# Attention with scores turned before the exponential, row sums from a ones column, and results kept by token until the FFN

## The chip, the cores and the metric

The kernel runs on one core of a Trainium2 chip. The metric is the device time of one execution in microseconds. The core has TensorE (PE; its weight loads are listed apart as PEld), VectorE (DVE), ScalarE (ACT), GpSimd (POOL) and the DMA queues, which SyncE (SP), POOL and ACT issue to.

## The reference

Three steps follow each other: attention over 4 batches, 8 heads, 576 tokens and 64 columns a head; a dense FFN over the 2304 tokens; and a top-1 mixture of 8 experts.

```
scores = q @ k.T / 8
thresh = max(scores, axis=-1) - tau
scores = where(scores >= thresh, scores, -1e9)
attn   = exp(scores - max(scores));  attn /= sum(attn) + 1e-9
x      = (attn @ v)  -> [2304, 512]
h = x @ w_in;  x = (h - tanh(h)) @ w_out          # 512 -> 2048 -> 512
e = argmax(x @ w_gate);  out = gate * eom * relu(x @ w1[e]) @ w2[e]   # 512 -> 1024 -> 512
```

## The kernel before

**Attention.** A pair is two heads. An iteration (8 of them) takes two pairs in 9 groups: four groups of pair 0, one with both pairs' 64-row tails (the fifth, `g == NK`), four of pair 1. A group has two tiles of 128 query rows by 576 keys (`a` = 0 and 1). All engines run written-out instruction streams that wait on semaphores; nothing is scheduled by a compiler. For group g TensorE issues `scores` of tile 0, four transposes of the group before, `scores` of tile 1, `times_v` of group g−2, then the rest of the transposes. A score tile is two halves of two (in the fifth group four) matmuls with 288 columns, into a pair of PSUM banks that each tile has alone. `row_max` reads the tile from PSUM, `threshold` makes the mask's threshold and the exponential's bias from it, ScalarE's `exponentials` writes the exponential of the raw scores to `prob`, and `mask` multiplies it by (score >= threshold), its accumulator giving the row sum. So the score banks are held until `mask` is done. Then TensorE transposes `prob` (eight blocks of 128 and a tail block) and the inverse row sums that `spread_inverse` wrote across a tile, ScalarE copies both out of PSUM, and `times_v` has V as its stationary operand, 64 columns wide: two heads sit in the two column halves of the array and give the result turned, channels on partitions. VectorE's `normalise` multiplies by the turned inverse and fills `xpair`, which SP stores once a pair.

Alongside, POOL splits q, k and w_in into a rounded part and a rest (`split_qk`, `split_win`), with f32r operands for the matmuls; attention's transposes and `times_v` are plain f32, and each f32 matmul that is no transpose appears twice in the trace.

**FFN.** Six blocks of 384 tokens. `load_x` brings a block's turned x twice; POOL's `split_x` makes the rest `x_lo`. In a block TensorE runs 16 steps: `hidden(f)`, 12 matmuls of 384 columns, then `down(f-2)`, 9 matmuls of 512 columns. In some steps the gate work of the block before is added: `transpose_y` (four transposes), `logits` (four f32 matmuls) and `ranks`. ScalarE does `tanh`, VectorE three passes of 384 columns a step.

**Experts.** Rows are scattered by expert, gathered in tiles of 128, and run through two products with weights that are loaded and split as they come.

Of the kernel before, what the change touches and what calls it, by code (L numbers as in the profile page):

```python
# [27 lines left out]
def build(nc, qk, v_main, v_tail, tau, w_in, w_out, w_gates, w_experts, out):  # L28
# [9 lines left out]
    P = 128  # L38
# [3 lines left out]
    TAIL = HD  # L42
# [38 lines left out]
    x_dram = nc.dram_tensor("x_t", [BATCHES, PER_BATCH, P, SEQ], f32, kind="Internal").ap()  # L81
    routed = nc.dram_tensor("routed", [E * REGION, ROW], f32, kind="Internal").ap()

    with ExitStack() as whole:
# [18 lines left out]
        tok = sb("tok", [P, BT])  # L103
        counts = sb("counts", [P, BT + 1, E], bf16)
        table = sb("table", [1, 256], i32)

# [14 lines left out]
        vm = [sb1(f"vm{s}", [P, 2, NK, HD]) for s in range(2)]  # L121

        vt = [sb1(f"vt{s}", [P, 2, 2, HD]) for s in range(2)]
        prob = [sb1(f"prob{r}", [P, 2 * SEQ]) for r in range(3)]
        spread = sb1("spread", [P, 2 * P])
        probt = [sb1(f"probt{r}", [P, 2, NK * P]) for r in range(3)]
        tailt = [sb1(f"tailt{r}", [P, 3 * P]) for r in range(3)]
        xpair = [sb1(f"xpair{s}", [P, SEQ]) for s in range(2)]
        win_raw = [sb1(f"win_raw{s}", [P, WCH]) for s in range(2)]
        tau_sb = sb1("tau_sb", [P, 1])  # L130
        cmul, cadd = sb1("cmul", [P, 2]), sb1("cadd", [P, 2])
        rowmax_sb, thr = sb1("rowmax_sb", [P, 2]), sb1("thr", [P, 2, 2])
        rowsum, rowsum_eps, rinv = sb1("rowsum", [P, 2]), sb1("rowsum_eps", [P, 2]), sb1("rinv", [P, 2])
# [15 lines left out]
        yt = [sb2(f"yt{s}", [P, DC, P]) for s in range(2)]  # L149
# [14 lines left out]
        t_cmp, s_cmp, s_sel = sb2("t_cmp", [1, E, TOKENS // P]), sb2("s_cmp", [1, SLOTS, E]), sb2("s_sel", [1, SLOTS, E])  # L164
        l_cmp, l_sel = sb2("l_cmp", [1, SLOTS, E - 2]), sb2("l_sel", [1, SLOTS, E - 2])
        s_load, s_exp, s_before, s_row, s_tmp = (sb2(n, [1, SLOTS]) for n in ("s_load", "s_exp", "s_before", "s_row", "s_tmp"))
# [22 lines left out]
        pt = [psum[:, 4 + a, :] for a in range(2)]  # L189
        tl, ot = psum[:, 6, :], psum[:, 7, :]  # L190
# [12 lines left out]
        scores_ready, max_ready, thr_ready, exp_ready, prob_ready = sem("scores_ready"), sem("max_ready"), sem("thr_ready"), sem("exp_ready"), sem("prob_ready")  # L203
        eps_ready, rinv_ready, spread_ready = sem("eps_ready"), sem("rinv_ready"), sem("spread_ready")
        transposed, copied, pv_ready, norm_ready, x_stored = sem("transposed"), sem("copied"), sem("pv_ready"), sem("norm_ready"), sems("x_stored", 2)
        phase1_done = sem("phase1_done")
        x_loaded, xhi_loaded, x_split = sems("x_loaded", 2), sems("xhi_loaded", 2), sem("x_split")
# [24 lines left out]
        def tiles(g):  # L232

            if g < NK:
                return [(0, 0, g), (0, 1, g)]
            if g == NK:
                return [(0, None, NK), (1, None, NK)]
            return [(1, 0, g - NK - 1), (1, 1, g - NK - 1)]
# [8 lines left out]
        def q_stationary(s, a, t):  # L247
            if t < NK:
                o = t * P if a == 0 else KW + TAIL + t * P
            else:  # L250
                o = NK * P if a == 0 else SEQ
            return qst[s][:, o:o + P]

# [8 lines left out]
        LAST_OF_PAIR = (NK, GROUPS - 1)  # L262

        def load_x(engine, into, k, loaded):

            for n in range(2):
                t = k % 3 * TB + n * (TB // 2)
                engine.dma_start(into[:, :, n * (TB // 2):(n + 1) * (TB // 2)],
                                 x_dram[k // 3 * 2 + t // SEQ].rearrange("c p n -> p c n")[:, :, t % SEQ:t % SEQ + TB // 2]).then_inc(loaded, 16)
# [3 lines left out]
        def _(sp):  # L273
# [4 lines left out]
            def load_v(s, p):  # L278
                sp.dma_start(vm[s][:, :, :, :], v_main[p].rearrange("k (a c d) -> k a c d", a=2, d=HD)).then_inc(v_loaded[s], 16)
                for h in range(2):  # L280
                    sp.dma_start(vt[s][h * HD:h * HD + HD, :, h, :], v_tail[p].rearrange("k (a d) -> k a d", a=2)).then_inc(v_loaded[s], 16)
# [14 lines left out]
            def stores(it, more):  # L296
                for s in range(2):
                    if more:
                        sp.wait_ge(qklo_ready[s], 2 * it + 2)
                        load_qk(s, 2 * it + 2 + s)  # L300
                        sp.wait_ge(winlo_ready, 2 * it + s + 1)
                        load_win(s, 2 * it + 2 + s)
                for s in range(2):
                    done = GROUPS * it + LAST_OF_PAIR[s] + 1
                    if more:
                        sp.wait_ge(pv_ready, done)
                        load_v(s, 2 * it + 2 + s)
                    sp.wait_ge(norm_ready, done)
                    sp.dma_start(x_pairs[2 * it + s], xpair[s][:, :]).then_inc(x_stored[s], 16)

            x_pairs = x_dram.rearrange("b c p n -> (b c) p n")
# [3 lines left out]
            for s in range(2):  # L315
                sp.wait_ge(x_stored[s], 16 * (ITERS // BATCHES))
            load_x(sp, x_lo[0].bitcast(f32), 0, x_loaded[0])
            stores(ITERS - 1, False)

            sp.wait_ge(norm_ready, GROUPS * ITERS)  # L320
            for f in range(2):
                sp.dma_start(wout_raw[f], w_out[:, f * D:f * D + D]).then_inc(woutraw_loaded[f], 16)
# [4 lines left out]
            for s in range(2):  # L327
                sp.wait_ge(x_stored[s], 16 * ITERS)
            sp.sem_inc(phase1_done, 1)

            load_x(sp, x_lo[1].bitcast(f32), 1, x_loaded[1])
# [14 lines left out]
            for k in range(2, BLOCKS):  # L346
                sp.wait_ge(h_ready, FC * (k - 1))
                load_x(sp, x_lo[k % 2].bitcast(f32), k, x_loaded[k % 2])
# [28 lines left out]
        def _(pool):  # L377
            def load_qk_hi(it, s):

                p = 2 * it + s  # L380
                if not isinstance(it, int):

                    pool.wait_ge(scores_ready, TILES * (it - 1) + 2 * LAST_OF_PAIR[s] + (1 if s == 0 else 2))
                pool.dma_start(qst[s][:, :].rearrange("p (a n) -> p a n", a=2)[:, :, 0:SEQ],
# [3 lines left out]
            def split_q(it, s):  # L388
# [3 lines left out]
                for a in range(2):  # L392
                    for o in (0, HALF):
                        q_low = qst[s][HD:P, a * KW + o:a * KW + o + HALF]
                        last = pool.tensor_tensor(q_low, raw[s][HD:P, a * SEQ + o:a * SEQ + o + HALF], q_low, ALU.subtract)
                last.then_inc(qklo_ready[s], 1)
# [37 lines left out]
            PHASE1_CONST = 3 + 1 + 2 + 4 + 3 + 1  # L434
# [9 lines left out]
            for s in range(2):  # L444
                pool.memset(qst[s][:, SEQ:SEQ + TAIL].bitcast(f32), 0.0).then_inc(step_const, 1)
            for h in range(2):
                pool.wait_ge(step_const, 6 + 2 * h)
                for s in range(2):
                    pool.memset(vt[s][h * HD:h * HD + HD, :, 1 - h, :], 0.0).then_inc(step_const, 1)
            pool.wait_ge(step_const, 10)  # L450

            pool.memset(cmul[:, 0:1], 1.0).then_inc(step_const, 1)
            pool.memset(cmul[:, 1:2], -SCALE).then_inc(step_const, 1)
            pool.memset(cadd[:, 1:2], 0.0).then_inc(step_const, 1)
# [4 lines left out]
            pool.tensor_scalar(cadd[:, 0:1], tau_sb[:, :], -1.0 / SCALE, None, ALU.mult).then_inc(step_const, 1)  # L459
# [14 lines left out]
            pool.iota(tok[:, :], pattern=[[P, BT]], base=0, channel_multiplier=1,  # L474
                      allow_small_or_imprecise_dtypes=True).then_inc(const_ready, 1)
# [9 lines left out]
            def split_x(k):  # L485

                wait(pool, h_ready, FC * (k - 1))
                load_x(pool, x_hi[k % 2], k, xhi_loaded[k % 2])
                pool.wait_ge(x_loaded[k % 2], 32 * (k // 2) + 32)
                pool.wait_ge(xhi_loaded[k % 2], 32 * (k // 2) + 32)  # L490
                for c in range(DC):
                    last = pool.tensor_tensor(x_lo[k % 2][:, c, :], x_lo[k % 2][:, c, :], x_hi[k % 2][:, c, :], ALU.subtract)
                last.then_inc(x_split, 1)

            for s in range(2):
                pool.wait_ge(x_stored[s], 16 * (ITERS // BATCHES))
            split_x(0)


            pool.wait_ge(phase1_done, 1)  # L500
            split_x(1)
# [3 lines left out]
            pool.wait_ge(step_const, PHASE1_CONST + 1)  # L505
# [15 lines left out]
            for k in range(BLOCKS):  # L521
                if k >= 1:
                    scatter_rows(k - 1)
                if k + 2 < BLOCKS:
                    split_x(k + 2)
# [78 lines left out]
        def _(pe):  # L604

            def scores(it, g, a):

                s, head, t = tiles(g)[a]
# [734 lines left out]
```

## Time and profile before

| | |
|---|---|
| time, median of 3 runs | 1094.75 us (1093.13 to 1095.3) |
| profiled execution | 1098.47 us, of which the span is 1096.9 us |
| granted TensorE clock, mean over the span | 0.981 |
| attention | from 15 to 339 us of the span |
| FFN, six blocks | 339 to about 766 us |
| routing and experts | to 1096.9 us |
| busy share of the span | PE 92%, PEld 80%, DVE 52%, POOL 37%, ACT 30% |

Times in the rows further down count from the span's start. Busy times of a PE are modelled and overlap, so the rate of a stream is read from the distance of its starts. A row's last part says what ended the idle time in front of it.

### The profile page before, as it was taken

To read this page: it belongs to the slowest core of one execution; us is meant where nothing else is said; L and a number is where in the kernel's file an instruction comes from. 1 tells how busy PE (TensorE), PEld (TensorE's weight loads), DVE (VectorE), ACT (ScalarE), POOL (GpSimd) and SP (SyncE) were. 2 spreads that over 40 slices of the span, in tenths; PEclk is the share of its full clock that TensorE was granted. 3 is DMA by queue.
4 is the path that set the end of the run, shared out by engine and by line. 5 is a ranking of instruction groups with operands and counts; after the bars stand their busy time and mean duration, and the time that the engine had idled before them with its cause. 6 is when DMAs were issued, how large, how long until landed. Compare 5 with 4: busy or idle time off the path is not lost.

```text
span 1096.9 us, 21564 instructions
## 1 busy us (share of the span) xinstructions
PE 1009.1 (92%) x6617; PEld 875.6 (80%) x6618; DVE 573.8 (52%) x1495; ACT 333.6 (30%) x621; POOL 401.8 (37%) x409
## 2 busy tenths in 40 slices
PE   3998998988989999999999999999399999999994
PEld 2887887877878989889899898898278888888783
DVE  3999999999996533433434424343422222323221
ACT  2666666656663111111121111211022222222220
POOL 5546355354442010030110301002577574756640
PEclk9999999999999999999999999999599999999998
DMA  7575556556534250030110300003799878787510
GB/s 227 184 232 178 159 189 201 168 166 203 157 91 117 78 163 1 1 87 1 60 27 0 86 0 17 12 1 134 241 367 325 279 242 279 233 260 253 191 79 19
DMA packets 60928, 156.51 MB, mean 143 GB/s; under 512 B 10590, under 2 KB 22878, under 8 KB 56800
## 3 DMA queue, kind: packets, MB, share of 16 engines
q1 hardware_dynamic: 34688, 74.51, 21.6%
q0 software_dynamic: 23184, 76.05, 21.3%
q10 hardware_dynamic: 3024, 5.53, 1.6%
q8 instruction: 20, 0.33, 0.1%
q14 instruction: 12, 0.10, 0.0%
HBM read 139.78 MB, written 17.59 MB: 143 GB/s over the span
## 4 chain that ended last, share of the span: by engine, by line
PE 56%; DVE 19%; issue 10%; DMA 9%; POOL 2%; POOLq 2%; ACT 0%; SPq 0%; DVEq 0%; ACTq 0%
PE psum L713 18%; PE psum L721 17%; DVE prob L1027 7%; DMA w_sb<-w_experts 7%; PE psum L855 6%; PE psum L835 5%; DVE rowmax_sb L1016 4%; PE psum L619 3%; DVE thr L1021 2%; PE psum L662 2%; PE psum L630 2%; PE psum L766 1%; DVE spread L1044 1%; POOLq L569 1%; POOL w_sb L542 1%
## 5 line engine op out<-in xcount | busy, mean ns | idle before, releaser
L542 POOL TENSOR_TENSOR w_sb<-w_raw,w_sb 128x1024 f32 (+1 forms) x64 | 150.9, 2385 | 89.0 <-DMA w_sb<-w_experts 89.0
L1116 DVE TENSOR_TENSOR g<-psum,tanh 128x384 f32<-128x384 f32 x96 | 53.4, 557 | 231.4 <-ACT tanh L920 231.2
L886 ACT ACTIVATE prob<-psum,thr 128x576 f32<-128x576 f32 x144 | 106.7, 741 | 135.8 <-DVE thr L1021 135.8
L619 PE MATMUL psum<-klo,qst 128*128 128x288 f32 x320 | 105.6, 346 | 41.6 <-DVE prob L1027 26.3
L920 ACT ACTIVATE tanh<-psum 128x384 f32<-128x384 f32 x96 | 47.2, 492 | 292.3 <-PE psum L713 292.3
L713 PE MATMUL psum<-x_hi,win_hi 128*128 128x384 f32 x384 | 132.6, 345 | 1.0 <-DVE g L1116 1.0
L713 PE MATMUL psum<-x_hi,win_lo 128*128 128x384 f32 x384 | 129.2, 337 | 0.0
L713 PE MATMUL psum<-x_lo,win_hi 128*128 128x384 f32 x384 | 129.0, 336 | 0.0
L518 POOL DMA_INDIRECT routed<-rows,slot x18 | 18.8, 1045 | 294.7 <-DVE slot L1186 291.0
L835 PE MATMUL psum<-w_sb,xt_hi 128*128 x368 | 119.8, 407 | 2.3 <-DVE xt_lo L1262 2.3
L855 PE MATMUL psum<-w_sb,ht_hi 128*128 x368 | 115.6, 395 | 4.2 <-DVE ht_lo L1268 4.2
L1027 DVE SCALAR_TENSOR_TENSOR prob<-psum,thr,prob 128x576 f32<-128x576 f32 x144 | 116.4, 808 | 0.4
L1016 DVE TENSOR_REDUCE rowmax_sb<-psum 128x1 f32<-128x576 f32 x144 | 108.3, 752 | 15.0 <-PE psum L619 15.0
L721 PE MATMUL psum<-wout_hi,g_lo 128*128 128x512 f32 x288 | 114.0, 396 | 0.0
L721 PE MATMUL psum<-wout_lo,g_hi 128*128 128x512 f32 x288 | 113.6, 395 | 0.0
L721 PE MATMUL psum<-wout_hi,g_hi 128*128 128x512 f32 x288 | 112.6, 391 | 0.9 <-DVE g_lo L1121 0.6
L619 PEld LDWEIGHTS psum<-klo,qst 128*128 128x128 f32 x320 | 62.3, 195 | 52.2 <-DVE prob L1027 35.0
L630 PE MATMUL psum<-ident,prob 128*128 128x128 f32 x576 | 92.0, 283 | 0.5 <-ACT probt L895 0.5
L619 PE MATMUL psum<-khi,qst 128*128 128x288 f32 x320 | 91.6, 302 | 0.0
L835 PEld LDWEIGHTS psum<-w_sb,xt_hi 128*128 128x128 f32 x368 | 68.8, 192 | 18.0 <-issue 3.0
L662 PE MATMUL psum<-probt,vm 128*64 128x128 f32 (+1 forms) x1280 | 81.9, 272 | 0.5 <-ACT tailt L898 0.5
L855 PEld LDWEIGHTS psum<-w_sb,ht_hi 128*128 128x128 f32 x368 | 67.6, 188 | 17.9 <-issue 4.9
(147 smaller groups left out, 1834.0 us busy)
## 6 DMA issues: line engine op xcount, KB each, us to landing
w_raw<-w_experts SPq DMA_DIRECT2D x64, 512.0 KB, 5.0
w_sb<-w_experts POOLq DMA_DIRECT2D x32, 1024.0 KB, 9.1
raw<-qk SPq DMA_DIRECT2D x16, 640.0 KB, 4.8
khi<-qk POOLq DMA_DIRECT2D x16, 640.0 KB, 5.3
qst<-qk POOLq DMA_DIRECT2D x16, 576.0 KB, 4.4
xr<-routed ACTq DMA_DIRECT2D x21, 257.0 KB, 6.0
raw<-qk SPq DMA_DIRECT2D x16, 288.0 KB, 4.0
x_t<-xpair SPq DMA_DIRECT2D x16, 288.0 KB, 2.2
```

Of the source, the lines that this page charges most:

```text
L542: pool.tensor_tensor(w_sb[:, columns(o + EW, CH)], raw_part[:, n * CH:n * CH + CH], w_sb[:, columns(o, CH)], ALU.subtract).then_inc(wlo_re ...
L619: last = pe.matmul(score[a][:, half, :], q_stationary(s, h, t), k[:, h, o:o + HALF], start=j == 0, stop=j == len(terms) - 1)
L630: last = pe.transpose(pt[a][:, k * P:k * P + P], prob[g % 3][:, o + k * P:o + k * P + P], ident[:, :])
L662: last = pe.matmul(ot[a * HD:a * HD + HD, out_at:out_at + width], st, mv, start=k == 0, stop=k == NK)
L713: last = pe.matmul(hps[f % 2], w[:, o:o + P], x[:, c, :], start=c == 0 and n == 0, stop=c == DC - 1 and n == 2)
L721: last = pe.matmul(yps[j], g[f % 4][:, t], w[:, f * D:f * D + D], start=f == 0 and n == 0, stop=f == FC - 1 and n == 2)
L835: last = pe.matmul(h3[b], x[:, c * P:c * P + P], w_sb[:, bass.ds(o + lo, BANK)], start=c == 0 and n == 0, stop=c == DC - 1 and n == 2)
L855: last = pe.matmul(y3, h[:, f * P:f * P + P], w_sb[:, bass.ds(o + lo, D)], start=f == 0 and n == 0, stop=f == EC - 1 and n == 2)
L886: act.activation(two(prob[g % 3][:, a * SEQ:a * SEQ + SEQ]), score[a], ACT.Exp, bias=thr[:, a, 1:2], scale=SCALE).then_inc(exp_ready, 1)
L1016: dve.tensor_reduce(rowmax_sb[:, a:a + 1], score[a], AX.XY, ALU.max).then_inc(max_ready, 1)
L1027: dve.scalar_tensor_tensor(tile, score[a], thr[:, a, 0:1], tile, ALU.is_ge, ALU.mult, accum_out=rowsum[:, a:a + 1]).then_inc(prob_ready, 1)
L1116: dve.tensor_tensor(g_sb[f % 2][:, :], hps[f % 2], tanh_sb[f % 2][:, :], ALU.subtract).then_inc(g_ready, 1)
```

## The change

**Scores by shift.** `row_max` writes the negated maximum; ScalarE's `shift` adds it to the scores and writes `shifted_sb`, which frees the score banks. TensorE transposes the shifted scores, four blocks (`u` = 0) and five (`u` = 1), into banks 4 to 6. ScalarE takes the exponential from there to `probt`, and VectorE's `mask` compares the turned shifted scores with a constant (`floor` = −8 tau). The copies, the thresholds and the inverse's transposes are gone.

**Row sums by TensorE, results by token.** V has a column of ones beside each head's 64 columns. `times_v` now has the turned probabilities as its stationary operand (128 by 128) and V with its ones as the moving one: one matmul with the tails of both heads (130 columns), then eight with 65. In the fifth group the widths are 260 and 130. Its column 65 is the row sum. `normalise` runs three groups later, by token, and each group is stored by itself.

**Turning in the FFN.** `x_dram` holds tokens on partitions. SP loads 128 tokens at a time; TensorE turns them (`turn_x`, four transposes) at steps 9, 11 and 13 of the block before, ScalarE writes the rounded part (`x_high`) and VectorE the rest (`x_low`), both from PSUM. POOL's `split_x` and its loads are gone. The first block's three tiles are turned at attention's end.

The core of the diff:

```diff
-                pe.wait_ge(prob_ready, TILES * it + 2 * g + a + 1)
-                wait(pe, copied, 3 * (G - 1) + a + 1)
-                for k in range(NK):
-                    last = pe.transpose(pt[a][:, k * P:k * P + P], prob[g % 3][:, o + k * P:o + k * P + P], ident[:, :])
+                pe.wait_ge(shifted, 2 * G + u + 1)
+                wait(pe, masked, 2 * (G - 1) + u + 1)
+                for at, o in ([(k * P, k * P) for k in range(NK)] if u == 0 else
+                              [(NK * P + k * P, SEQ + TAIL + k * P) for k in range(NK)] + [(2 * NK * P, NK * P)]):
+                    last = pe.transpose(pt_all[:, at:at + P], shifted_sb[g % 3][:, o:o + P], ident[:, :])
                 last.then_inc(transposed, 1)
...
+                pe.wait_ge(masked, 2 * G + 2)
                 wait(pe, norm_ready, G)
...
-                            last = pe.matmul(ot[a * HD:a * HD + HD, out_at:out_at + width], st, mv, start=k == 0, stop=k == NK)
+                pe.matmul(out_at(g), p[:, 2 * NK * P:2 * SEQ], tails, start=True, stop=False)
+                for a in range(2):
+                    for k in range(NK):
+                        values = vm[:, :, a, k, :] if g == NK else vm[:, s, a, k, :]
+                        o = (a * NK + k) * P
+                        last = pe.matmul(out_at(g)[:, a * w:(a + 1) * w], p[:, o:o + P], values, start=False, stop=(a, k) == (1, NK - 1))
                 last.then_inc(pv_ready, 1)
...
                 scores(it, g, 1)
+                if g >= 1 or not start:
+                    transposes(*before(it, g, 1), 1)
                 if g >= 2 or not start:
                     times_v(*before(it, g, 2))
-                if g >= 1 or not start:
-                    transposes(*before(it, g, 1), 1)
-                if g >= 1 or not start:
-                    transposes_tail(*before(it, g, 1))
...
+            def next_x(k, j):
+
+                wait(pe, yt_copied, BT * (k - 1))
+                pe.wait_ge(x_split, BT * k + j)
+                turn_x(k, j, tps)
...
+                act.activation(two(shifted_sb[g % 3][:, a * SEQ:a * SEQ + SEQ]), score[a], ACT.Identity,
+                               bias=negmax[:, a:a + 1]).then_inc(shifted, 1)
...
+                act.activation(probt[g % 3][:, UNIT[u]], pt_all[:, UNIT[u]], ACT.Exp, scale=SCALE).then_inc(exp_ready, 1)
...
+                if done:
+                    sum_eps(*before(it, g, 3))
                 row_max(it, g, 0)
-                if old:
-                    sum_eps(*before(it, g, 1))
-                threshold(it, g, 0)
-                if old:
-                    inverse(*before(it, g, 1))
+                if done:
+                    inverse(*before(it, g, 3))
+                if done:
+                    normalise(*before(it, g, 3))
+                if old:
+                    mask(*before(it, g, 1), 0)
                 row_max(it, g, 1)
                 if old:
-                    spread_inverse(*before(it, g, 1))
-                threshold(it, g, 1)
-                mask(it, g, 0)
-                if g >= 2 or not start:
-                    normalise(*before(it, g, 2))
-                mask(it, g, 1)
+                    mask(*before(it, g, 1), 1)
...
+                for g in range(GROUPS):
+                    sp.wait_ge(norm_ready, GROUPS * it + g + 1)
+                    sp.dma_start(x_dram[it][g], xn[g % 3][:, :, :].rearrange("p a d -> p (a d)")).then_inc(x_stored[g % 3], 16)
```

TensorE's order in attention's loop, from the last score matmul of a group to the first of the next, before. `prob` is the masked exponential, `spread` the inverse row sums across a tile, `probt` and `tailt` the turned copies, `x4` a run of four.

```order
L619 MATMUL psum<-khi,qst 128x288
L647 REGISTER_ALU
L662 MATMUL psum<-probt,vm 64x128 x8
L662 MATMUL psum<-tailt,vt 64x128 x2
L229 REGISTER_ALU
L630 MATMUL psum<-ident,prob 128x128 x4
L636 REGISTER_ALU
L229 REGISTER_ALU
L638 MATMUL psum<-ident,prob 128x128
L640 MATMUL psum<-ident,spread 128x128
L229 REGISTER_ALU
L619 MATMUL psum<-klo,qst 128x288
```

The same place in the change:

```order
L625 MATMUL psum<-khi,qst 128x288
L632 REGISTER_ALU
L233 REGISTER_ALU
L636 MATMUL psum<-ident,shifted 128x128 x5
L651 MATMUL psum<-vt,probt 128x130
L656 MATMUL psum<-vm,probt 128x65 x8
L233 REGISTER_ALU
L625 MATMUL psum<-klo,qst 128x288
```

The second transposes moved ahead of `times_v`, the inverse's transpose went, and the output of `times_v` went from 64 by 128 to 128 by 65.

VectorE's order over one group, from its first row maximum to the next group's, before:

```order
L1016 TENSOR_REDUCE rowmax_sb<-psum 128x1
L1032 TENSOR_SCALAR rowsum_eps<-rowsum 128x2
L1021 SCALAR_TENSOR_TENSOR thr<-cmul,rowmax_sb,cadd 128x2
L1036 RECIPROCAL rinv<-rowsum_eps 128x2
L1016 TENSOR_REDUCE rowmax_sb<-psum 128x1
L1044 COPY spread<-rinv 128x128
L1021 SCALAR_TENSOR_TENSOR thr<-cmul,rowmax_sb,cadd 128x2
L1027 SCALAR_TENSOR_TENSOR prob,rowsum<-psum,thr,prob 128x576
L1057 TENSOR_TENSOR xpair<-psum,tailt 128x128
L1027 SCALAR_TENSOR_TENSOR prob,rowsum<-psum,thr,prob 128x576
L1016 TENSOR_REDUCE rowmax_sb<-psum 128x1
```

And in the change:

```order
L1026 TENSOR_REDUCE negmax<-psum 128x1
L1049 RECIPROCAL rinv<-rowsum_eps 128x2
L1056 TENSOR_TENSOR xn<-psum,rinv 128x128
L1032 SCALAR_TENSOR_TENSOR probt<-psum,floor,probt 128x512
L1026 TENSOR_REDUCE negmax<-psum 128x1
L1032 SCALAR_TENSOR_TENSOR probt<-psum,floor,probt 128x640
L1044 TENSOR_SCALAR rowsum_eps<-psum 128x2
L1026 TENSOR_REDUCE negmax<-psum 128x1
```

Three instructions of small or SBUF-only operands went (two thresholds and the spread), the normalising multiply moved ahead of the first mask, and the masks work on the group before.

## Rows read from the trace of the kernel before

**Rows 1.** Windows of two stages; busy us and instructions per engine, granted clock, DMA.
```profile
15.00:335.00 320.00, 286.64 (x2923) 247.70 (x2924) 306.75 (x885) 196.24 (x357) 151.93 (x211) 0.99 0.57 175
...
404.00:762.00 358.00, 357.42 (x1893) 322.88 (x1892) 137.34 (x355) 58.89 (x120) 38.24 (x40) 1.00 0.11 29
```

**Rows 2.** Groups by line and shape, 0 to 375 us: busy us, mean ns.
```profile
L1027 DVE SCALAR_TENSOR_TENSOR prob<-psum,thr,prob 128x576 f32<-128x576 f32 x144 | 116.4, 808 | 0.4
L1016 DVE TENSOR_REDUCE rowmax_sb<-psum 128x1 f32<-128x576 f32 x144 | 108.3, 752 | 15.0 <-PE psum L619 15.0
L886 ACT ACTIVATE prob<-psum,thr 128x576 f32<-128x576 f32 x144 | 106.7, 741 | 135.8 <-DVE thr L1021 135.8
...
L1021 DVE SCALAR_TENSOR_TENSOR thr<-cmul,rowmax_sb,cadd 128x2 f32<-128x2 f32 x144 | 57.8, 402 | 0.1
```

**Rows 3.** Timeline of one group near the end of attention: start us, us, engine.
```profile
327.35 0.75 DVE L1016 TENSOR_REDUCE rowmax_sb<-psum 128x1 f32<-128x576 f32 x1
...
328.14 0.22 DVE L1021 SCALAR_TENSOR_TENSOR thr<-cmul,rowmax_sb,cadd 128x2 f32<-128x2 f32 x1
...
328.27 0.16 DVE L1036 RECIPROCAL rinv<-rowsum_eps 128x2 f32<-128x2 f32 x1
...
329.46 0.42 PEld L630 LDWEIGHTS psum<-ident,prob 128*128 128x128 f32 x4 [0.17 <-issue]
...
330.02 0.28 DVE L1057 TENSOR_TENSOR xpair<-psum,tailt 128x128 f32<-128x128 f32 x1
...
330.15 0.19 PEld L619 LDWEIGHTS psum<-klo,qst 128*128 128x128 f32 x1
...
330.68 0.47 PEld L630 LDWEIGHTS psum<-ident,prob 128*128 128x128 f32 x4
...
330.98 0.76 DVE L1016 TENSOR_REDUCE rowmax_sb<-psum 128x1 f32<-128x576 f32 x1
...
331.11 0.19 PEld L619 LDWEIGHTS psum<-klo,qst 128*128 128x128 f32 x1
...
331.84 0.85 PEld L662 LDWEIGHTS psum<-probt,vm 128*64 128x64 f32 x16 [0.16 <-issue]
...
333.08 0.42 PEld L630 LDWEIGHTS psum<-ident,prob 128*128 128x128 f32 x4 [0.17 <-issue]
```

**Rows 4.** Timeline around 205 us, VectorE beside GpSimd.
```profile
204.43 3.34 POOL L402 TENSOR_TENSOR klo<-raw,khi 128x320 fp32r<-128x320 f32 x4
...
205.30 0.83 DVE L1021 SCALAR_TENSOR_TENSOR thr<-cmul,rowmax_sb,cadd 128x2 f32<-128x2 f32 x1
```

**Rows 5.** Timeline of weight loads, logits in the third stage's block one.
```profile
420.50 1.10 PEld L766 LDWEIGHTS psum<-wg,yt 128*128 128x128 f32 x8
...
420.74 0.19 PEld L766 LDWEIGHTS psum<-wg,yt 128*128 128x128 f32 x1
...
421.52 0.19 PEld L713 LDWEIGHTS psum<-x_hi,win_hi 128*128 128x128 f32 x1
```

**Rows 6.** The chain that ended last, 448 to 464 us: start us, us.
```profile
453.80 2.10 PE psum L713 x12
455.91 2.08 PE psum L721 x9
457.99 2.10 PE psum L713 x12
```

**Rows 7.** Timeline of TensorE, one step of the FFN with a transpose.
```profile
414.05 0.39 PE L721 MATMUL psum<-wout_hi,g_hi 128*128 128x512 f32 x1
...
418.65 0.39 PE L721 MATMUL psum<-wout_hi,g_hi 128*128 128x512 f32 x1
```

**Rows 8.** Timeline of TensorE: fourth group's first scores, and the first FFN matmul.
```profile
30.24 0.40 PE L619 MATMUL psum<-klo,qst 128*128 128x288 f32 x1
...
338.85 0.44 PE L713 MATMUL psum<-x_hi,win_hi 128*128 128x384 f32 x1
```

**Rows 9.** Waits of 338 to 362 us: total us, times, longest.
```profile
PE psum L713 <- DVE g L1116: 1.0, 1, 1.0
```

More of the change, by code:

```diff
@@ L262, in build @@
         LAST_OF_PAIR = (NK, GROUPS - 1)
[L264 to L269, printed above, removed]
+        X_AT = (9, 11, 13)
+        HALF_ITERS = ITERS * 2 // BATCHES
+        assert GROUPS % 3 == 0 and HALF_ITERS == DC and 2 * GROUPS == BLOCKS * BT
         @block.sync
@@ L326, in _ @@
             sp.wait_ge(winlo_ready, 2 * ITERS)
-            for s in range(2):
-                sp.wait_ge(x_stored[s], 16 * ITERS)
+            for f in range(2):
+                sp.dma_start(wout_raw[f], w_out[:, f * D:f * D + D]).then_inc(woutraw_loaded[f], 16)
+            for r in range(3):
+                sp.wait_ge(x_stored[r], 16 * (GROUPS // 3) * ITERS)
             sp.sem_inc(phase1_done, 1)
-            load_x(sp, x_lo[1].bitcast(f32), 1, x_loaded[1])
+            for j in range(BT):
+                load_x(1, j)
             for f in range(2, FC):
@@ L346, in _ @@
             for k in range(2, BLOCKS):
-                sp.wait_ge(h_ready, FC * (k - 1))
-                load_x(sp, x_lo[k % 2].bitcast(f32), k, x_loaded[k % 2])
+                for j in range(BT):
+                    load_x(k, j)
             sp.wait_ge(glo_ready, BLOCKS * FC)
@@ L391, in split_q @@
                 pool.wait_ge(qkhi_loaded[s], 32 * it + 32)
[L392 to L396, printed above, removed]
+                q_low = q_rows(s, slice(HD, P))
+                pool.tensor_tensor(q_low, raw[s][HD:P, 0:2 * SEQ].rearrange("p (a n) -> p a n", a=2), q_low, ALU.subtract).then_inc(qklo_ready[s], 1)
             def split_k(it, s):
@@ L483, in _ @@
                     split_win(it, s)
[L485 to L497, printed above, removed]
             pool.wait_ge(phase1_done, 1)
-            split_x(1)
             kw = dict(channel_multiplier=0, allow_small_or_imprecise_dtypes=True)
@@ L519, in scatter_rows @@
                                             in_=rows[:, j, :], in_offset=None).then_inc(scattered, 16)
[L521 to L525, printed above, removed]
+            for k in range(BLOCKS - 1):
+                scatter_rows(k)
             def load_hi(e, s, part, pieces=(0, 1)):
@@ L694, in _ @@
             times_v(ITERS - 1, GROUPS - 2)
-            transposes_tail(*last_group)
+            pe.wait_ge(shifted, TILES * ITERS)
+            for j in range(BT):
+                turn_x(0, j, xps[j])
             times_v(*last_group)
@@ L782, in tokens_block @@
                         down(k, f - 2)
+                    if more and f in X_AT:
+                        next_x(k + 1, X_AT.index(f))
                     if not start:
@@ L910, in _ @@
                     group(it, g, False)
-            copies(ITERS - 1, GROUPS - 1)
+            for u in range(2):
+                exponentials(ITERS - 1, GROUPS - 1, u)
+            for j in range(BT):
+                x_high(0, j, 0, xps[j])
             act.wait_ge(norm_ready, GROUPS * ITERS)
@@ L1065, in normalise @@
+            def normalise(it, g):
+                dve.wait_ge(rinv_ready, GROUPS * it + g + 1)
+                wait(dve, x_stored[g % 3], 16 * (GROUPS // 3 * it + g // 3))
+                for rows, o in halves(g):
+                    last = dve.tensor_tensor(xn[g % 3][rows, :, :], o[:, :, 0:HD],
+                                             rinv[rows, :].unsqueeze(2).to_broadcast([o.shape[0], 2, HD]), ALU.mult)
                 last.then_inc(norm_ready, 1)
             def group(it, g, start):
-                old = g >= 1 or not start
+                old, done = g >= 1 or not start, g >= 3 or not start
+                if done:
+                    sum_eps(*before(it, g, 3))
@@ L1192, in tokens_block @@
                     gelu_free(k, f)
+                    if more and f in X_AT:
+                        x_low(k + 1, X_AT.index(f), 1 - s, tps)
                     if not start:
```

339 lines of the change are left out of this document (169 added, 170 removed).

## The prediction

> **What bounds the kernel now.** I read the stage windows first, to see which engine is full where. In attention VectorE is busy 306.8 of 320 us and TensorE's modelled busy time is 286.6; in the FFN TensorE is busy 357.4 of 358 us while VectorE has 137.3 and ScalarE 58.9 [rows 1]. So attention is VectorE's stage, the FFN is TensorE's, and a change that moves work between them has two prices. The routing and expert stages aren't touched, and I count them as equal.
>
> The groups by line say what fills VectorE: two row maxima of 752 ns and two masks of 808 ns per group, and two thresholds, which move two elements a partition and still average 402 ns [rows 2]. The timeline shows why: with POOL idle a threshold takes 0.22 us [rows 3]; inside a POOL split of 3.34 us one takes 0.83 [rows 4]. Both of its tensors lie in SBUF. The masks, with one operand in PSUM, keep about 0.8.
>
> Undisturbed, a group takes 330.98 − 327.35 = 3.63 us on VectorE. TensorE needs 333.08 − 329.46 = 3.62 us for the same group, with no wait on VectorE in it [rows 3]. The two are level where POOL is quiet. Over the whole loop the mean is higher: from the fourth group's scores at 30.24 to the first FFN matmul at 338.85 there are 308.6 us for 69 groups, 4.47 a group [rows 8]. The difference is POOL's disturbance, the double scores of every ninth group, and the waits that follow.
>
> **The change, engine by engine.**
>
> VectorE loses two thresholds and the spread per group; what stays either reads PSUM or is a reciprocal. The quiet 3.63 us less three handoffs of about 0.13 (an estimate: the reciprocal starts 0.13 after the threshold, [rows 3]) is 3.2 to 3.3, and POOL should no longer stretch it. ScalarE now writes 576 columns twice and 512 and 640 once; at 741 ns for 576 [rows 2] that is about 2.96 us. Both are below what TensorE will need.
>
> TensorE, per plain group, from distances of starts:
> - two score tiles, 0.53 us each (330.15 to 330.68, [rows 3]): 1.06;
> - nine transposes. Four take 0.43 (330.68 to 331.11), six with a fresh start 0.69 (329.46 to 330.15) [rows 3], so 0.108 to 0.115 each; I take 0.11: 0.99;
> - `times_v`. Before: 20 instructions in 333.08 − 331.84 − 0.17 = 1.07 us [rows 3], because two heads share the array. Now it is nine f32 matmuls, 18 instructions, each with a load of 128 f32 columns ahead of it. The row nearest to that is the logits: the same kind of load with only 16 moving columns. Of eight loads the second starts at 420.74, and the next line's first at 421.52: seven distances in 0.78, 0.111 us each [rows 5]. So few columns can't be the limit there; the load is. A pass of 65 columns streams in about 0.055 us, by a transpose's 0.108 for 128, so it hides behind the load, and the one of 130 nearly. 18 × 0.111 = 2.01.
>
> Sum 4.06 us. The two gaps of 0.16 and 0.17 us around `times_v` [rows 3] stand only where the matmul's shape goes to 64 columns and back, so I drop them. A fifth group adds 1.06 for its scores and 2 × (0.22 − 0.11) = 0.21 for the 260-column pass: 1.27.
>
> From the fourth group on: 69 × 4.06 + 8 × 1.27 = 290.3. The pipeline then owes one group's transposes (0.99), two `times_v` (4.02) and the twelve transposes of the first block's x (1.32): 6.3. Together 296.6 against 308.6: **−12.0 us**. I leave the first three groups at their 30.24; whatever the new order does there is worth at most one or two us either way.
>
> Now the new wait. `times_v` of group g−2 writes one PSUM region and waits until `normalise` of g−3 has read it, and that multiply stands behind group g's first row maximum. A maximum starts about 0.83 us after its tile's first load (330.15 to 330.98, [rows 3]); 0.75 for itself, 0.16 for the reciprocal, 0.28 for a multiply of 128 by 128 [rows 3], overlaps and handoffs about cancelling, gives 2.0 us. TensorE gets to `times_v` after 0.53 + 0.43 + 0.53 + 0.55 = 2.04. Behind the waiting instruction stands the whole next group. It fits with nothing to spare, so I charge 0.02 us a group, and 0.15 where the multiply comes in two halves: **+2.5 us**. Bounds: nothing, and 10.
>
> The other waits have room. A score tile needs the shift of the one two tiles back, which ends some 2 us ahead; transposes need a mask of the group before, 2 us ahead. POOL's split has the same work in fewer instructions. SP now issues 72 stores instead of 16 and its queue has them ahead of the next V; each store has three groups, 12 us, before its buffer is wanted.
>
> The FFN gains 15 turnings (three in each of five blocks) on the engine that is full. A step with four transposes takes 418.65 − 414.05 = 4.60 us [rows 7], one without takes 457.99 − 453.80 = 4.19 [rows 6]: 0.41 each, **+6.2 us**. Nothing covers that. ScalarE's copy and VectorE's subtraction lie in the idle parts of a step [rows 1]. Taking `split_x` and its loads off POOL returns nothing, since TensorE didn't wait for them. At the FFN's start TensorE already waits 1.0 us for g [rows 9], behind a load of w_out that is issued after the last `normalise`; with sums and reciprocal after the last `times_v` that comes about half a us later: **+0.6**.
>
> Sum: −12.0 + 2.5 + 6.2 + 0.6 = −2.7 us, from 1098.5 to 1095.8 in the profiled execution. That execution lies 3.7 above the median shown, so on the median: **1092.0 us**, 0.25% faster. About 0.2%, 2.2 us, is what a measurement of this kernel can tell from no change.
>
> **A rule against it.** The chain shows 12 matmuls of 384 columns in 2.10 us and nine of 512 in 2.08 [rows 6], 0.175 and 0.231 each; the difference of 0.056 per 128 columns leaves under 0.01 us that isn't streaming, although each has a load of its own. Loads are thus hidden on the full array. The Trainium skill ("TensorE: Matmul & The Clock Gate", Part 3, the mechanism) says that a weight load overlaps a running matmul only when the row groups differ. By that rule `times_v` would pay load and stream, and the time would be that of rival 3; the trace disagrees with it here.
>
> **Rivals.**
> 1. *`normalise` sets the pace of `times_v`* (slower). If the chain to it is 2.2 to 2.3 us rather than 2.0, TensorE stands 0.15 to 0.25 a group: 10 to 17 us instead of 2.5, so 1100 to 1107. It decides from 0.06 us a group. For it: no slack in the sum, and a multiply with a broadcast operand that no row shows. Against it: VectorE has 0.8 us a group free to be early with everything else. 0.20.
> 2. *The gaps around `times_v` stay*, because they belong to its waits: 0.33 × 70 = 23 us, 1115. Against it: the logits also wait, and have none. 0.05.
> 3. *Loads and streams of f32 add up*: 18 × 0.055 = 1.0 us a group, 70 us, 1162. 0.03.
> 4. *Saved equals lost*: with 0.114 for a load and 0.115 for a transpose the loop gives back 7 us: about 1095 to 1098, no change to slightly slower. 0.15.
> 5. *Loads cost half of the logits' pace*; then TensorE needs 3.1 us, VectorE's 3.3 sets the loop, and attention falls by 55 us: 1040. Speaks against it: eight loads at 0.111. 0.04.
>
> **How the numbers follow.** The forecast has 0.53: TensorE-bound attention at 4.0 to 4.15 a group, 1084 to 1098, of which 0.39 faster, 0.12 same, 0.02 slower. Rival 1 gives 0.17 slower and 0.03 same, rivals 2 and 3 0.08 slower, rival 4 0.06 same and 0.09 slower, rival 5 0.04 faster. Faster 0.43, same 0.21, slower 0.36. The range 1083 to 1106 leaves out rivals 2, 3 and 5 and the far ends of the others, under 2 in 10. The likeliest case's own range is 1084 to 1098.
>
> **What the new profile would show.** In attention's windows TensorE without idle time, VectorE at about 80%, no line of VectorE whose mean grows beside POOL. `times_v` loads 0.111 us apart, 18 a group; groups 4.06 us apart. The first FFN matmul near 329 us, and FFN blocks with 1.2 us more each. I am wrong if weight loads of `times_v` wait on VectorE's multiply, if their distance is over 0.12, or if the gaps of 0.16 stay.

## The result, and the profile after

| | before | after |
|---|---|---|
| median | 1095.03 us (4 runs, 1093.13 to 1096.18) | 1107.18 us (4 runs, 1104.39 to 1108.72) |
| profiled execution, its span | 1098.47, 1096.9 us | 1106.46, 1104.9 us |

The change is slower: ratio 1.0092, 95% interval [1.0061, 1.0123], where the forecast was 1092.0 and a range up to 1106. By the medians it is 12.15 us slower, by the two profiled spans 8.0. What follows explains the spans. The other 4 us stay open: the profiled execution lies 3.4 above the median before and 0.7 below it after, and later runs of the kernel before spread from 1091.7 to 1107.5.

Three marks divide the span. They are the first two lines here, of the change's timeline of TensorE (the fourth group's first scores, the first FFN matmul), and the third, of its weight loads (the last block's transposes of y).

```profile
27.02 0.38 PE L625 MATMUL psum<-klo,qst 128*128 128x288 f32 x1
...
339.50 0.41 PE L707 MATMUL psum<-x_hi,win_hi 128*128 128x384 f32 x1
...
772.25 1.50 PEld L752 LDWEIGHTS psum<-ident,rows 128*128 128x128 f32 x12
```

In the kernel before, the first two stand in [rows 8], and the third is this line:

```profile
765.20 1.50 PEld L758 LDWEIGHTS psum<-ident,rows 128*128 128x128 f32 x12
```

| stretch | before | after | difference | forecast |
|---|---|---|---|---|
| to the fourth group's scores | 30.24 | 27.02 | −3.22 | 0 |
| from there to the first FFN matmul | 308.61 | 312.48 | +3.87 | −9.5 |
| from there to the last transposes of y | 426.35 | 432.75 | +6.40 | +6.8 |
| from there to the end | 331.70 | 332.65 | +0.95 | 0 |

The second row is the miss: 13.4 us (3.87 + 9.5). (The last varies between 331.0 and 337.6 in the profiles of the runs below that leave nothing out, so its 0.95 says nothing.)

The stage windows that answer to [rows 1]; columns as there:

```profile
15.00:335.00 320.00, 312.74 (x2556) 304.93 (x2556) 248.06 (x513) 184.87 (x288) 141.18 (x170) 0.99 0.57 173
410.00:770.00 360.00, 359.20 (x1927) 324.62 (x1926) 142.52 (x362) 64.69 (x130) 16.68 (x18) 1.00 0.07 23
```

The change did what it says: VectorE is busy for 78% of attention, TensorE for 98%. And the groups by line and shape, 0 to 375 us, that answer to [rows 2]:

```profile
L1026 DVE TENSOR_REDUCE negmax<-psum 128x1 f32<-128x576 f32 x144 | 108.4, 753 | 37.7 <-PE psum L625 37.6
L1032 DVE SCALAR_TENSOR_TENSOR probt<-psum,floor,probt 128x640 f32<-128x640 f32 x72 | 63.1, 876 | 2.9 <-ACT probt L896 2.8
L651 PEld LDWEIGHTS psum<-vt,probt 128*128 128x128 f32 x144 | 21.7, 190 | 12.2 <-issue 8.8
L1056 DVE TENSOR_TENSOR xn<-psum,rinv 128x128 f32<-128x128 f32 x64 | 18.7, 292 | 9.3 <-DMA x_heads<-xn 4.9 <-DVE rinv L1049 0.2
L1049 DVE RECIPROCAL rinv<-rowsum_eps 128x2 f32<-128x2 f32 x72 | 11.2, 155 | 0.1
```

No line of VectorE is stretched. Two lines have idle time that belongs to the new order: 12.2 us ahead of the first load of `times_v` (L651), and 4.9 us of VectorE ahead of a multiply (L1056), put down to a store.

**The wait in every group.** The timeline of one group of the change, VectorE and weight loads, answers to [rows 3]:

```profile
216.38 0.19 PEld L625 LDWEIGHTS psum<-klo,qst 128*128 128x128 f32 x1
...
217.21 0.76 DVE L1026 TENSOR_REDUCE negmax<-psum 128x1 f32<-128x576 f32 x1 [0.42 <-PE psum L625]
...
217.85 0.59 PEld L636 LDWEIGHTS psum<-ident,shifted 128*128 128x128 f32 x5
...
217.89 0.15 DVE L1049 RECIPROCAL rinv<-rowsum_eps 128x2 f32<-128x2 f32 x1
218.19 0.29 DVE L1056 TENSOR_TENSOR xn<-psum,rinv 128x128 f32<-128x128 f32 x1
...
218.59 0.30 PEld L651 LDWEIGHTS psum<-vt,probt 128*128 128x128 f32 x2
...
220.59 0.19 PEld L625 LDWEIGHTS psum<-klo,qst 128*128 128x128 f32 x1
```

The five transposes need 5 × 0.11 us, so TensorE is ready for `times_v` at 218.40. The multiply ends at 218.48 and the load starts 0.11 later. `times_v` itself takes 220.59 − 218.59 = 2.00. The first loads of `times_v` in the same group of two iterations, nine groups apart:

```profile
210.25 0.30 PEld L651 LDWEIGHTS psum<-vt,probt 128*128 128x128 f32 x2 [0.33 <-issue]
...
249.15 0.30 PEld L651 LDWEIGHTS psum<-vt,probt 128*128 128x128 f32 x2 [0.33 <-issue]
```

An iteration takes 38.90 us. The forecast without a wait was 9 × 4.06 + 1.27 = 37.81.

The group shown is one of three in nine with a long wait. In most groups the multiply starts 0.04 us behind the reciprocal's end; in groups 0, 3 and 6 of an iteration it starts 0.15 behind. There the trace has a register instruction of VectorE's sequencer in between, at the line of the wait for the store's buffer; in the kernel the count that this wait compares with changes in just these groups. That line in the change, VectorE, 210 to 250 us (DVEq is the sequencer); the first of the three begins at 218.1, between the reciprocal's end at 218.04 and the multiply at 218.19:

```profile
L233 DVEq FUSED_REGOPS  x3: 53/53/57, 218.1 to 244.1; - x3
```

**One long stall.** Four views of the change between 27 and 54 us: VectorE's timeline, SP's issues (a row that groups several has the start of the first), the weight loads, and the windows behind the stall.

```profile
28.69 0.29 DVE L1056 TENSOR_TENSOR xn<-psum,rinv 128x128 f32<-128x128 f32 x1
...
46.92 0.29 DVE L1056 TENSOR_TENSOR xn<-psum,rinv 128x128 f32<-128x128 f32 x1 [4.92 <-DMA x_heads<-xn]
```

```profile
25.07 0.44 SPq L285 DMA_DIRECT2D raw<-qk  x1
35.17 0.34 SPq L293 DMA_DIRECT2D win_raw<-w_in  x1
...
37.02 0.33 SPq L293 DMA_DIRECT2D win_raw<-w_in  x1
37.63 17.31 SPq L314 DMA_DIRECT2D x_heads<-xn  x5
```

```profile
38.33 0.30 PEld L651 LDWEIGHTS psum<-vt,probt 128*128 128x128 f32 x2
...
41.82 0.59 PEld L636 LDWEIGHTS psum<-ident,shifted 128*128 128x128 f32 x5
47.29 0.50 PEld L651 LDWEIGHTS psum<-vt,probt 128*128 128x128 f32 x2 [4.88 <-issue]
47.89 3.80 PEld L656 LDWEIGHTS psum<-vm,probt 128*128 128x128 f32 x16
51.57 0.34 PEld L625 LDWEIGHTS psum<-klo,qst 128*128 128x128 f32 x1
...
54.56 0.30 PEld L651 LDWEIGHTS psum<-vt,probt 128*128 128x128 f32 x2 [0.30 <-issue]
```

```profile
47.30:51.60 4.30, 4.28 (x18) 4.11 (x19) 2.03 (x3) 0.74 (x1) 4.22 (x4) 0.50 0.05 15
51.60:53.20 1.60, 1.60 (x11) 1.59 (x10) 0.53 (x3) 0.00 (x0) 1.60 (x3) 0.60 0.04 10
```

The first group's result is ready at 28.98, but SP stands 10 us in front of a load of w_in, whose buffer is free only when POOL has split it. The store behind it is issued at 37.63, 8.65 us late, and the multiply that wants its buffer runs at 46.92: 9.3 us from issue, where the median of all 72 stores is 2.5. TensorE stood idle for 4.88 us, and behind that its granted clock was 0.50, the lower level (1.2 GHz): `times_v` took 51.57 − 47.29 = 4.28 instead of 2.01, and the next scores and transposes 0.6 more. Together 7.75 us. From `times_v` to `times_v` the two groups took 8.96 and 7.27 us, where the same groups of later iterations take 4.17 and 4.63 with their ordinary waits: the store's own share is 7.4.

### The profile page after: what moved, and what is told of

The parts are those of the page before. It is cut to its first block, busy times and chain, and to the rows that moved or that the text cites. A ratio compares the mean times of both kernels' runs of the same rounds, so it can differ in the third digit from the quotient of the medians.

```text
span 1104.9 us, 20691 instructions
## 1 busy us (share of the span) xinstructions
PE 1042.9 (94%) x6305; PEld 940.7 (85%) x6306; DVE 516.2 (47%) x1139; ACT 331.5 (30%) x567; POOL 361.5 (33%) x332
## 4 chain that ended last, share of the span: by engine, by line
PE 81%; DMA 7%; issue 4%; POOL 2%; DVE 2%; POOLq 1%; ACT 1%; SPq 0%; DVEq 0%
PE psum L707 18%; PE psum L715 17%; PE psum L656 11%; PE psum L625 8%; PE psum L857 7%; PE psum L636 6%; PE psum L837 6%; DMA w_sb<-w_experts 5%; PE psum L651 2%; PE psum L760 1%; PE psum L847 1%; POOL w_sb L548 1%; DMA khi<-qk 1%; POOLq L575 1%; PE psum L752 1%
## 5 line engine op out<-in xcount | busy, mean ns | idle before, releaser
L656 PE MATMUL psum<-vm,probt 128*128 128x65 f32 (+1 forms) x1152 | 138.4, 274 | 0.0
L656 PEld LDWEIGHTS psum<-vm,probt 128*128 128x128 f32 x1152 | 136.5, 193 | 0.6
L1026 DVE TENSOR_REDUCE negmax<-psum 128x1 f32<-128x576 f32 x144 | 108.4, 753 | 37.7 <-PE psum L625 37.6
L896 ACT ACTIVATE probt<-psum 128x512 f32<-128x512 f32 (+1 forms) x144 | 93.8, 652 | 106.3 <-PE psum L636 106.3
L888 ACT ACTIVATE shifted<-psum,negmax 128x576 f32<-128x576 f32 x144 | 106.3, 738 | 41.5 <-DVE negmax L1026 41.4
L1032 DVE SCALAR_TENSOR_TENSOR probt<-psum,floor,probt 128x512 f32<-128x512 f32 (+1 forms) x144 | 116.7, 811 | 4.3 <-ACT probt L896 4.0
L625 PE MATMUL psum<-klo,qst 128*128 128x288 f32 x320 | 102.5, 337 | 16.6 <-POOLq L472 15.4
L636 PE MATMUL psum<-ident,shifted 128*128 128x128 f32 x648 | 94.8, 274 | 0.0
```

Of the source, the lines that this page charges most:

```text
L625: last = pe.matmul(score[a][:, half, :], q_stationary(s, h, t), k[:, h, o:o + HALF], start=j == 0, stop=j == len(terms) - 1)
L636: last = pe.transpose(pt_all[:, at:at + P], shifted_sb[g % 3][:, o:o + P], ident[:, :])
L656: last = pe.matmul(out_at(g)[:, a * w:(a + 1) * w], p[:, o:o + P], values, start=False, stop=(a, k) == (1, NK - 1))
L888: act.activation(two(shifted_sb[g % 3][:, a * SEQ:a * SEQ + SEQ]), score[a], ACT.Identity, bias=negmax[:, a:a + 1]).then_inc(shifted, 1)
L896: act.activation(probt[g % 3][:, UNIT[u]], pt_all[:, UNIT[u]], ACT.Exp, scale=SCALE).then_inc(exp_ready, 1)
L1026: dve.tensor_reduce(negmax[:, a:a + 1], score[a], AX.XY, ALU.max, negate=True).then_inc(max_ready, 1)
```

## The experiments

The theory after the result: the 13.4 us are a wait of `times_v` for `normalise` in every group (forecast's first rival), and the one store. The rival: something else of the new order holds TensorE, and what is taken away comes back elsewhere. The ratios are to runs of the kernel before that were made beside these (median 1098.18 us beside the first four kernels, 1097.81 beside the others); the marks are each read from one profiled execution.

**Six buffers for the results.**

```diff
+        xn += [sb1(f"xn{r}", [P, 2, HD]) for r in range(3, 6)]
...
-                wait(dve, x_stored[g % 3], 16 * (GROUPS // 3 * it + g // 3))
+                wait(dve, x_stored[g % 6], 16 * ((2 if g % 6 < 3 else 1) * it + g // 6))
```

> Only the buffers that the stores read from change: six instead of three, so a normalise waits for the store of six groups earlier (three at an iteration's start). Theory: the one stall of 4.9 us at 42 us of the span, and the slow TensorE clock behind it (4.28 us for a times_v of 2.01, 0.6 us more in the scores and transposes that follow), are that store's: 7.0 to 7.7 us less than the change's profiled 1106.5, so 1098.8 to 1099.5. Rival: the store is only the first of several late things; the splits of the third pair end at 52.8 us and its first scores would now want them at 52.4, and V of that pair is late too, so the stall moves there: 0 to 3 us less, 1103.5 to 1106.5. The loop's period of 38.90 us per iteration stays in both.

Measured: 1100.12 us (10 runs), ratio to before 1.0035 [1.0007, 1.0064]; profiled 1100.91. The stall is gone and the first FFN matmul is 6.84 us earlier:

```profile
332.66 0.41 PE L710 MATMUL psum<-x_hi,win_hi 128*128 128x384 f32 x1
```

The theory gave 7.0 to 7.7, and 1098.8 to 1099.5 for the whole, which 1100.91 misses: the stretch behind the last transposes of y was 1.3 us longer than in the change. The rival has a small part: a wait of 0.4 us for the third pair's splits came up at 53.8. The period stayed, 38.9 us an iteration.

**The multiply first.**

```diff
+                if done:
+                    inverse(*before(it, g, 3))
+                if done:
+                    normalise(*before(it, g, 3))
                 row_max(it, g, 0)
-                if done:
-                    inverse(*before(it, g, 3))
-                if done:
-                    normalise(*before(it, g, 3))
```

> Only VectorE's order changes: the sum, the reciprocal and the multiply of group g-3 go ahead of the first row maximum of group g. Theory: times_v waits for normalise in every group (0.06 to 0.19 us, 0.5 behind the fifth group's two halves), 1.18 us an iteration; now normalise ends 1 us earlier and the period falls from 38.90 to 37.7 us, 8 to 9 us less than 1106.5 in all: 1097.5 to 1098.5, with the stall of 4.9 us at 42 us still there. Rival: the waits belong to something else that VectorE does (masks or shifts, which the later row maximum now delays by 0.2 us a group): the period stays at 38.9 or grows, 1106 to 1110.

Measured: 1096.66 us (10 runs), ratio 1.0001 [0.9972, 1.0029]; profiled 1095.97. First loads of `times_v`, nine groups apart:

```profile
203.45 0.30 PEld L651 LDWEIGHTS psum<-vt,probt 128*128 128x128 f32 x2
...
207.50 0.30 PEld L651 LDWEIGHTS psum<-vt,probt 128*128 128x128 f32 x2
...
241.16 0.30 PEld L651 LDWEIGHTS psum<-vt,probt 128*128 128x128 f32 x2
```

The first FFN matmul of this kernel:

```profile
329.06 0.41 PE L707 MATMUL psum<-x_hi,win_hi 128*128 128x384 f32 x1
```

37.71 us an iteration and 4.05 a plain group: 1.19 less than the change, and 0.1 under the forecast's sum without a wait. So the wait cost 1.19 an iteration, 0.13 a group. The first FFN matmul came 10.4 us earlier; 0.7 of that is a loop that began earlier (first scores after 14.7 us of waiting instead of 15.4). A stall of 4.4 us at 41 us stood, as expected.

**Both.** The two edits above in one kernel.

> Six buffers and the new order of VectorE together. Theory: the two causes are apart and add up, 7.5 + 8.5 = 16 us less than 1106.5: 1090 to 1091, which is 7 to 8 us under the profiled kernel before (1098.5), and near the forecast's 1095.8 less its 2.5 us for the wait. Rival: with both gone TensorE comes to the third pair's scores before its splits are ready (they end at 52.8 us), and 2 to 5 us come back there: 1093 to 1096.

Measured: 1092.48 us (12 runs), ratio 0.9950 [0.9922, 0.9978]; profiled 1092.31. The first FFN matmul, and a wait ahead of the third pair's scores:

```profile
323.62 0.41 PE L710 MATMUL psum<-x_hi,win_hi 128*128 128x384 f32 x1
```

```profile
53.23 0.19 PEld L628 LDWEIGHTS psum<-klo,qst 128*128 128x128 f32 x1 [0.63 <-ACT shifted L891]
```

It comes 15.9 us earlier than in the change; the two alone gave 6.8 and 10.4. They add up to within 1.4 us. Counted from the fourth group's scores (27.18, 25.94 and 26.99 in the three kernels), which leaves out the loops' different starts, the gains are 7.0, 9.4 and 15.9 and add up to within 0.5. The 0.63 us are the rival's part here. The row names the shift, but that had ended at 52.57; POOL's split of that pair ended at 53.01, 0.22 ahead of the load, as it was 0.23 ahead with six buffers alone (53.53 and 53.76). The end lies between the theory's 1090 to 1091 and the rival's 1093.

**SP's stores first, three buffers.**

```diff
                 for s in range(2):
                     if more:
                         sp.wait_ge(qklo_ready[s], 2 * it + 2)
                         load_qk(s, 2 * it + 2 + s)
-                        sp.wait_ge(winlo_ready, 2 * it + s + 1)
-                        load_win(s, 2 * it + 2 + s)
                 for g in range(GROUPS):
+                    if more and g == 2:
+                        for s in range(2):
+                            sp.wait_ge(winlo_ready, 2 * it + s + 1)
+                            load_win(s, 2 * it + 2 + s)
```

> Three buffers as in the change; only SP's order changes: the stores of an iteration's first two groups are issued before SP waits for the split w_in, not behind it. Theory A (the queue's order is the cause: the first store was ready near 30 us, but issued at 37.63): it is issued by 32 us, lands in time, and the time is that of the six buffers, 1098.8 to 1099.5. Theory B (the transfer is the cause: the store took 9.2 us to land beside 2.6 MB of loads, against a median of 2.5): the first store is in time, but the second or third is late in its place, and at least half of the stall stays: 1102 to 1106.

Measured: 1100.83 us (10 runs), ratio 1.0027 [0.9996, 1.0058]; profiled 1098.06. SP's issues:

```profile
29.74 0.44 SPq L285 DMA_DIRECT2D raw<-qk  x1
30.45 3.62 SPq L316 DMA_DIRECT2D x_heads<-xn  x2
36.00 1.73 SPq L293 DMA_DIRECT2D win_raw<-w_in  x2
```

```profile
332.05 0.41 PE L709 MATMUL psum<-x_hi,win_hi 128*128 128x384 f32 x1
```

The stall is gone and the first FFN matmul is 7.45 us earlier, with three buffers. Theory A holds for the remedy. The slow landing was a condition too: 28.98 + 8.65 + 9.29 = 46.92, against 42.0 when the buffer was wanted, so with a landing of 2.5 us the late issue alone would have done no harm.

**The two orders, no more buffers.** The multiply first and the stores first.

> The two changes of order without more buffers: VectorE's sum, reciprocal and multiply ahead of the row maximum, and SP's first two stores ahead of its wait for the split w_in. Theory: the same as with six buffers and the new order (1092.3 profiled, first FFN matmul at 323.6 us), since the stall was one of order: 1090 to 1094, first FFN matmul at 322 to 325. Rival: three buffers are too few once TensorE runs at 4.05 us a group, and some store is late again: first FFN matmul at 327 or later, 1096 or more.

Measured: 1092.94 us (12 runs), ratio 0.9937 [0.9912, 0.9961]; profiled 1094.51. The fourth group's first scores and the first FFN matmul:

```profile
26.41 0.38 PE L627 MATMUL psum<-klo,qst 128*128 128x288 f32 x1
...
322.37 0.41 PE L709 MATMUL psum<-x_hi,win_hi 128*128 128x384 f32 x1
```

Three buffers are enough; in the window 15 to 320 us TensorE is busy for 304.26 of 305 us. The stretch between the two lines is 295.96 us, where the forecast without a wait had 296.6.

**And VectorE's first g ahead of the split of w_out.** Here g is h − tanh(h), which VectorE makes for the FFN's second product.

```diff
+                    gelu_free(k, f)
                     if start:
                         split_wout(f)
-                    gelu_free(k, f)
```

> The kernel with both orders, and in the FFN's first block VectorE makes g of a step before it splits that step's w_out, so that the first g doesn't stand behind the load of w_out. Theory: the wait of 1.8 us for g before the third step goes, and what takes its place (w_out's rest, wanted one step later) is shorter: 1 to 2 us less than the kernel with both orders. Rival: the rest of w_out is then as late as g was, since its load is issued only behind the last normalise: no difference within 0.5 us.

Measured: 1090.52 us (12 runs), ratio 0.9928 [0.9899, 0.9957]; profiled 1090.67. Between the first FFN matmul and the last transposes of y the profiles differ by 1.0 us, the lower end of the theory's 1 to 2; the wait for g (1.2 us) went, and one of 0.8 us for w_out's rest came, which accounts for 0.4 of it. The intervals of this kernel and the one before overlap, so whether it is faster than that one stays open. Both beat the kernel before.

**One transpose instead of four in the FFN's turnings.**

```diff
-                turn_x(k, j, tps)
+                turn_x(k, j, tps, 1)
```

> The kernel with both orders, with one of four transposes in each of the 15 turnings between FFN steps (the other three channel blocks of x are left out, so x and the routing are not the reference's, and the expert stage's length is not compared). Theory: nothing covers them, 45 transposes at 0.108 us: the time from the first FFN matmul to the last transposes of y falls by 4.5 to 5.3 us. Rival: part of them lies in waits of TensorE for g, which then grow: 0 to 3 us.

Weight loads of this kernel: the first turning in the FFN and the last transposes of y; behind them the same two of the kernel with both orders.

```profile
364.18 0.14 PEld L676 LDWEIGHTS psum<-ident,xin 128*128 128x128 f32 x1
...
753.11 1.50 PEld L754 LDWEIGHTS psum<-ident,rows 128*128 128x128 f32 x12
```

```profile
361.38 0.59 PEld L676 LDWEIGHTS psum<-ident,xin 128*128 128x128 f32 x4
...
755.29 1.50 PEld L754 LDWEIGHTS psum<-ident,rows 128*128 128x128 f32 x12
```

388.93 us between them, against 755.29 − 361.38 = 393.91 with all four: 4.98 less for 45 transposes, 0.111 each. Counted from the first FFN matmul, as the expectation had it, it is only 2.9, in the rival's range. But the missing 2.1 lie ahead of the first turning, where no transpose was left out: there this execution waited 1.8 us for g instead of 1.2 and had a granted clock of 0.85 from 330 to 340 us, against 1.00. So I count from the first turning, a mark chosen after the result, and by it nothing covers the turnings.

**Half of `times_v`.**

```diff
-                    for k in range(NK):
+                    for k in range(NK // 2):
```

> The kernel with both orders, with four of the eight matmuls of 65 columns in times_v left out (half of the keys' values, so x and the routing are not the reference's; the period of attention is read, not the total). Theory: TensorE is the bound and a matmul costs its two loads, 8 loads at 0.111 us are 0.89 a group; VectorE then needs about 3.3 us for its seven instructions and becomes the bound, so a plain group takes 3.2 to 3.35 us instead of 4.05. Rival 1: a matmul costs its streams (0.055 an instruction), 3.6 us a group. Rival 2: VectorE is already near its limit at 4.05 us and the group stays above 3.8.

VectorE and weight loads of this kernel:

```profile
213.77 0.76 DVE L1028 TENSOR_REDUCE negmax<-psum 128x1 f32<-128x576 f32 x1
...
217.32 0.75 DVE L1028 TENSOR_REDUCE negmax<-psum 128x1 f32<-128x576 f32 x1
...
217.88 0.30 PEld L653 LDWEIGHTS psum<-vt,probt 128*128 128x128 f32 x2
...
219.00 0.19 PEld L627 LDWEIGHTS psum<-klo,qst 128*128 128x128 f32 x1
```

`times_v` takes 219.00 − 217.88 = 1.12 us instead of 2.01: 0.89 for eight loads, as the theory had it. But the iteration (first loads at 213.85 and 246.99) takes 33.14 us, so a group gains only (37.71 − 33.14) / 9 = 0.51 and a plain one takes some 3.5. TensorE now waits for shifts, these for row maxima, and VectorE goes round in 3.54 to 3.70 us in the plain groups from 213 to 239 us, of which its pauses are 0.1 to 0.3. The price of a load is as the theory had it and rival 1's is not. The group's 3.5 is above the theory's 3.2 to 3.35, below rival 2's 3.8, and near rival 1's 3.6, but because VectorE limits it.

## Why the prediction was wrong

- **The loop's sum without waits was right.** 4.06 us a plain group was forecast, 4.05 stands where no wait is left (the multiply first); 296.6 us for the stretch, and 295.96 with both orders; `times_v` 2.01 and 2.00 to 2.01; a load 0.111, and eight of them left out took off 0.89. The gaps of 0.16 of [rows 3] did not stay; the 0.15 to 0.33 ahead of `times_v` in the change belong to the multiply, since they went with its move. So loads hide streams also in f32, and rival 3, which had `times_v` at 3 us, falls. The Trainium skill ("TensorE: Matmul & The Clock Gate", Part 3, the mechanism) says that a load overlaps a running matmul only when the row groups differ; the trace disagrees with it here too. The section's opening also lets a load into a background weight buffer run ahead; the overlap here fits that, and the prediction did not weigh it.
- **The first step that failed: "It fits with nothing to spare, so I charge 0.02 us a group".** The term of 2.5 us for the wait on `normalise` was mis-sized; it was 1.19 an iteration, 9.1 us for 69 groups. The chain was put at 2.0 us by letting overlaps and handoffs cancel. In the group shown it is 2.21: 0.83 to the maximum, 0.68 to the reciprocal, 0.30 to the multiply, 0.29 for it, 0.11 to the load. TensorE's 2.04 was right (2.03). The forecast's first rival had this chain at 2.2 to 2.3 us and said that 0.06 a group decides; the forecast chose its value without a margin. The waits differ by group: against the 4.05 of the multiply first, most plain groups take 0.06 more, those with the register instruction 0.11 to 0.17, the one at the iteration's turn 0.18, and the one behind the multiply in two halves 4.63 instead of 4.26, where the forecast had charged 0.15. So 0.11 of the 2.21 goes with the register instruction, in one group of three. Six buffers left the period as it was; their count too changes in groups 0, 3 and 6.
- **The second: "each store has three groups, 12 us, before its buffer is wanted".** The room was 13 us. What stood ahead of the store in SP's queue was read for the next V alone, not for the store itself: 8.65 us behind a wait for POOL's split, and then 9.3 us to land. The idle time was 4.9 us, the lower clock behind it cost 2.9, and net of ordinary waits the store cost 7.4. With the wait above (9.1 − 2.5 = 6.6) that is 14.0; the loop's 4.05 instead of 4.06 gives back 0.7, so 13.3, against a miss of 13.4.
- **The first three groups were left at nothing** and gave 3.2 us: the score banks come free with the shift, so the second group's scores waited 1.1 us for it instead of 2.2 for a mask, the third's second tile 0.7 where the first tile had waited 1.1, and a wait of 0.8 for the spread went: 2.3 of it. Nothing in the prediction forecast this gain; it made the miss smaller by luck.
- **The FFN was right:** 6.2 for the turnings, 4.98 for three quarters of them (6.6 for all, by proportion); 6.40 measured in all, of 6.8. The term of 0.6 for the late g was too large: TensorE's wait for it went from 1.0 to 1.1 us.
- **VectorE's room was overstated,** 3.2 to 3.3 a group instead of 3.54 to 3.70 with its pauses. That cost the forecast nothing, as the group takes 4.05, but rival 5's 1040 us was out of reach: with eight of the 18 loads gone the loop stops at VectorE.
- **The sum of rival 4 was off by itself:** 7 us on 1092.0 are 1099, not 1095 to 1098.
- **The median:** from span to span the miss is 10.7 us (−2.7 forecast, +8.0 measured), from median to median 15.2. The difference is where the profiled executions lie in their spread, as said above; no run here explains it.

## What to carry to other kernels

A wait that the sum places level with its deadline has a price. Add the handoffs (here 0.04 to 0.15 us each, the longer ones with a register instruction of the sequencer in between) before calling two chains equal; if VectorE's order is free, put what releases a PSUM bank ahead of what only starts the next tile. Where an in-order queue gets many small stores, list every wait that stands ahead of the first one, in the first iteration too, when all loads run at once. And a stall on TensorE costs more than its length if the clock falls: here 7.75 us for 4.9.

## What was not expected of the hardware

A store of 64 KB took 9.3 us from its issue to the multiply that it released, beside the loads issued from 35 to 38 us, where the median is 2.5; that the loads slowed it is not shown by a run. After 4.88 us of idle time the granted clock was 0.50 for the next 4.3 us and 0.60 for 1.6 more, with TensorE busy throughout. And VectorE needed 3.54 to 3.70 us a group, 0.1 to 0.3 of it pauses, where eight of the 18 instructions of `times_v` were left out; the estimate from its rows had been 3.2 to 3.3.
